# Shares in the order of their parts, the last E tile rounded ahead of y, and the last y in pieces: a fused two-layer kernel on one core

### What is the reference?

```python
out = einsum('hk,bskhg->bshg', softmax(weight), windows_of(x))      # x'
y = (sigmoid(x' @ w_gate) * (x' @ w_val)) @ w_out                   # 192 -> 1536 -> 192
h = y @ w_in
z = where(h > 0, h, exp(min(h, 0)) - 1) @ w_out2                    # 192 -> 2048 -> 192
```

### Which lines change?

In `share_mm`, UP takes kinds 0 and 2 of each tile first, and kind 1 of each tile after them; kinds 3 and 4 stay behind. Ahead of kind 0 it waits for `hi_done`, ahead of kind 1 for `lo_done`. LOW follows the same order. At the end, `full_product` takes kinds 0, 2 and 3 of E tiles 12 to 14 ahead of the wait for `lo_done`, and kinds 1 and 4 behind it; tile 15 keeps its order (3, 4, 0, 1, 2), with the wait for `hi_done` ahead of kind 3 and that for `lo_done` ahead of kind 4. ACT, at the start of a G phase behind an E phase, rounds E tile 15 first, then changes its table, takes the sigmoid of G tile 0, and only then copies y. DVE does its parts of y behind its multiplication of the tile, at tiles 0, 1 and 2 (2, 3 and 4 in block 1's G phase), cut into five pieces. The last y is taken by ACT at tiles 4 and 6 and split by DVE at tiles 5, 7, 8, 9 and 10.

```diff
@@ share_mm (PE)
-                kind = k % 3 if k < 3 * tiles else 3 + (k - 3 * tiles) % 2
-                share = shares[k // 3 if k < 3 * tiles else (k - 3 * tiles) // 2]
+                if k < 2 * tiles:
+                    share, kind = shares[k // 2], 2 * (k % 2)
+                elif k < 3 * tiles:
+                    share, kind = shares[k - 2 * tiles], 1
+                else:
+                    share, kind = shares[(k - 3 * tiles) // 2], 3 + (k - 3 * tiles) % 2
...
                 if rows is UP:
                     if kind == 0:
+                        pe.wait_ge(hi_done, share.done)
+                    if kind == 1:
                         pe.wait_ge(lo_done, share.done)
...
-                                          start=False, stop=share.last and kind in (2, 4))
+                                          start=False, stop=share.last and kind in (1, 4))
@@ the end (PE)
             for t in range(NE - 4, NE - 1):
                 share = e_tile_share(t, end + NE, y_acc)
+                pe.wait_ge(hi_done, share.done)
+                full_product(share, 0, False, False)
+                full_product(share, 2, False, False)
+                full_product(share, 3, False, False)
                 pe.wait_ge(lo_done, share.done)
-                for k in range(4):
-                    full_product(share, k, False, False)
+                full_product(share, 1, False, False)
                 full_product(share, 4, False, False).then_inc(share_done, 1)
             share = e_tile_share(NE - 1, end + NE, y_acc)
+            pe.wait_ge(hi_done, share.done)
+            full_product(share, 3, False, False)
             pe.wait_ge(lo_done, share.done)
-            full_product(share, 3, False, False)
             full_product(share, 4, False, True).then_inc(last_b_done, 1)
@@ take_y (ACT) is cut into take_y_a (L437) and take_y_b (L438)
@@ g_phase (ACT)
-                if prev == "E":
-                    set_table(ACT.Sigmoid, 2 * (n - 2) + 3)
...
                     if prev == "E" and t == 0:
-                        act.wait_ge(hid_done, base)
+                        hi_part(base, -1)
+                        set_table(ACT.Sigmoid, 2 * (n - 2) + 3)
+                    bend(base, t, ACT.Sigmoid, hid[2 * (t % 2)])
+                    if prev == "E" and t == 0:
                         take_y(base - NE, y_acc)
-                        hi_part(base, -1)
-                    bend(base, t, ACT.Sigmoid, hid[2 * (t % 2)])
@@ e_phase (ACT)
                     if aside == "last y" and t == 4:
                         act.wait_ge(val_done, BLOCKS * NG)
-                        take_y(base, y_acc, xs)
+                        take_y_a(base, y_acc, xs)
+                    if aside == "last y" and t == 6:
+                        take_y_b(y_acc)
@@ split_y (DVE): parts 0 to 4 are L589, L592, L596, L598, L601
@@ g_phase (DVE)
-                y_at = {None: NG, "G": 2, "E": 0}[prev]
+                y_from = z_acc if prev == "G" else y_acc
                 for t in range(NG):
-                    if y_at <= t < y_at + 3:
-                        split_y(t - y_at, n - 1, z_acc if prev == "G" else y_acc)
...
                     nc.vector.tensor_tensor(hidden[:, t % RING], hid[2 * (t % 2) + 1][:], curve[:, t % 2],
                                             ALU.mult).then_inc(hidden_done, 1)
+                    if t == {"E": 0, "G": 2}.get(prev):
+                        split_y(0, n - 1, y_from)
+                        split_y(1, n - 1, y_from)
+                    if t == {"E": 1, "G": 3}.get(prev):
+                        split_y(2, n - 1, y_from)
+                        split_y(3, n - 1, y_from)
+                    if t == {"E": 2, "G": 4}.get(prev):
+                        split_y(4, n - 1, y_from)
@@ e_phase (DVE)
-                    if aside == "last y" and 0 <= t - 4 < 3:
-                        split_y(t - 4, n + 1, y_acc, xs)
+                    if aside == "last y" and t in (5, 7, 8, 9, 10):
+                        split_y((5, 7, 8, 9, 10).index(t), n + 1, y_acc, xs)
```

More of the change, by code:

```diff
@@ L433, in split_x, with take_y_a, take_y_b, take_y @@
                 nc.scalar.copy(inp[:, 2 * c], mixed[:, c]).then_inc(x_hi, 1)
-            def take_y(done, acc, inp=ys):
+            def take_y_a(done, acc, inp=ys):
                 act.wait_ge(share_done, done)
                 nc.scalar.copy(inp[:, 0], acc[0][:]).then_inc(y_hi, 1)
+            def take_y_b(acc):
                 nc.scalar.copy(y_low[:], acc[1][UP]).then_inc(y_lowered, 1)
+            def take_y(done, acc):
+                take_y_a(done, acc)
+                take_y_b(acc)
             def take_z(base, n, acc=z_acc):
@@ L590, in split_y @@
                                             ALU.subtract).then_inc(y_free, 1)
+                if part == 1:
                     dve.wait_ge(y_lowered, n + 1)
@@ L593, in split_y @@
                                             ALU.add).then_inc(y_free, 1)
-                if part == 1:
+                if part == 2:
                     dve.wait_ge(y_free, 2 * (n + 1))
                     nc.vector.tensor_copy(y_sum[UP], y_sum[LOW]).then_inc(y_step, 1)
+                if part == 3:
                     dve.wait_ge(y_step, 3 * n + 1)
                     nc.vector.tensor_copy(inp[:, 2], y_sum[:]).then_inc(y_step, 1)
-                if part == 2:
+                if part == 4:
                     dve.wait_ge(y_step, 3 * n + 2)
```

### Where does the old version spend its time?

How to read it: one execution, slowest core, us unless ns; L and a number is a source line. 1 busy time by engine, 2 the same in 40 slices (tenths; PEclk the granted TensorE clock), 3 DMA queues, 4 the chain that set the end, 5 groups by cost and what they waited for, 6 DMA issues and landing times.

```text
span 1225.5 us, 27140 instructions
## 1 busy us (share of the span) xinstructions
PE 1205.6 (98%) x10220; PEld 962.3 (79%) x10220; DVE 923.1 (75%) x1503; ACT 627.4 (51%) x1083; POOL 84.9 (7%) x84
## 2 busy tenths in 40 slices
PE   5999999999999999999999999999999999999998
PEld 3887777877778777787777778777787777877786
DVE  7787777777777877778777787777777777777876
ACT  4555545454554545545455454554545555364554
POOL 3551001010010100101000010100101001010000
PEclk9999999999999999999999999999999999999999
DMA  6311101001010010100101000110101101001000
GB/s 200 90 35 36 31 18 34 30 17 30 17 34 30 17 30 17 40 24 17 30 18 46 17 23 24 34 30 17 34 15 32 30 17 34 30 17 30 18 2 25
DMA packets 14342, 39.09 MB, mean 32 GB/s; under 512 B 2288, under 2 KB 2288, under 8 KB 14320
## 3 DMA queue, kind: packets, MB, share of 16 engines
q1 hardware_dynamic: 14176, 38.78, 11.3%
q10 hardware_dynamic: 144, 0.01, 0.0%
HBM read 15.71 MB, written 6.29 MB: 18 GB/s over the span
## 4 chain that ended last, share of the span: by engine, by line
PE 95%; DVE 3%; ACT 1%; DMA 1%; issue 0%; SPq 0%; ACTq 0%; DVEq 0%
PE hid L219 53%; PE z_acc_a L250 14%; PE y_acc_a L250 10%; PE z_acc_b L250 9%; PE y_acc_b L250 7%; PE z_acc_a L262 1%; DVE mixed L560 1%; PE z_acc_b L262 1%; DVE h_split L582 0%; DVE hidden L619 0%; DVE hidden L643 0%; DMA ys<-ys 0%; DMA cw<-conv_w 0%; PE y_acc_a L273 0%; DVE below L640 0%
## 5 line engine op out<-in xcount | busy, mean ns | idle before, releaser
L219 PE MATMUL hid<-xs,gw 64*128 64x512 f32 x3240 | 622.8, 392 | 0.0
L219 PEld LDWEIGHTS hid<-xs,gw 64*128 64x128 f32 x3240 | 484.2, 184 | 72.8
L219 PE MATMUL hid<-ys,ew 64*128 64x512 f32 x2160 | 478.0, 393 | 0.0
L429 ACT CAST h_split<-hidden 128x512 fp32r<-128x512 f32 x448 | 276.9, 618 | 314.7 <-DVE hidden L619 284.2
L424 ACT ACTIVATE curve<-hid 128x512 f32<-128x512 f32 x448 | 265.9, 598 | 263.8 <-PE hid L219 263.2
L219 PEld LDWEIGHTS hid<-ys,ew 64*128 64x128 f32 x2160 | 359.7, 184 | 49.7
L582 DVE TENSOR_TENSOR h_split<-hidden,h_split 128x512 fp32r<-128x512 f32 x448 | 315.3, 704 | 63.8 <-ACT h_split L429 60.9
L619 DVE TENSOR_TENSOR hidden<-hid,curve 128x512 f32<-128x512 f32 x192 | 132.5, 690 | 115.5 <-PE hid L219 112.8
L250 PE MATMUL z_acc_a<-h_split,ew 64*128 64x512 f32 x720 | 193.0, 396 | 0.6 <-DVE h_split L582 0.6
L262 PE MATMUL z_acc_a<-h_split,ew 64*128 64x512 f32 x720 | 187.0, 392 | 0.0
L643 DVE SCALAR_TENSOR_TENSOR hidden<-hid,below 128x512 f32<-128x512 f32 x256 | 177.1, 692 | 8.8
(11 more groups left out here) (82 smaller groups left out, 942.5 us busy)
## 6 DMA issues: line engine op xcount, KB each, us to landing
x_in<-x_windows SPq DMA_DIRECT2D x16, 518.0 KB, 3.2
ys<-ys SPq DMA_DIRECT2D x32, 256.0 KB, 3.6
xs<-xs SPq DMA_DIRECT2D x32, 256.0 KB, 3.7
out<-z_out SPq DMA_DIRECT2D x16, 256.0 KB, 2.0
raw_g<-g_weights SPq DMA_DIRECT2D x12, 288.0 KB, 4.0
raw_e<-e_weights SPq DMA_DIRECT2D x8, 384.0 KB, 4.9
out<-z_out SPq DMA_DIRECT2D x16, 128.0 KB, 2.3
x_in<-x_windows SPq DMA_DIRECT2D x2, 259.0 KB, 2.8
```

The source lines that it names most:

```text
L219: return nc.tensor.matmul(acc[:], w[rows, at:at + P], inp[rows, features], start=s == 0, stop=s == HID - 1)
L429: nc.scalar.copy(h_split[:, t % RING, 0], hidden[:, t % RING]).then_inc(hi_done, 1)
```

### How fast was the old version?

| what | value |
|---|---|
| median of three executions | 1228.13 us (1227.71 to 1228.25) |
| the profiled execution | 1227.31 us |
| its span, first to last instruction | 1225.5 us |
| mean granted TensorE clock | 1.000 (2.4 GHz) |
| busy share: PE, DVE, ACT, POOL | 98%, 75%, 51%, 7% |

### What was expected?

PE, busy for 98% of the span, bounds the kernel, so only its stalls can be won: 2.5 + 3.35 + 0.20 - 0.07 + 0.91 = 6.9 us, 1228.13 to 1221.2 us. Range 1220.2 to 1224.6.

### What happened to the run time?

Run time went down by 0.57%.

| | before | after |
|---|---|---|
| median (6 executions each) | 1228.16 us | 1221.07 us (1220.55 to 1221.33) |
| ratio after / before | | 0.9943, 95% interval 0.993 to 0.9956 |
| profiled execution, span | 1225.5 us | 1218.7 us |

The change saves 7.1 us. The forecast was 1221.2 us.

A forecast was written before the change was run, and what follows sets the result against it.

The forecast's parts named there:

- E starts: Step 2 of each E phase: PE's stall for low parts of tiles 0 and 1 goes, 2.5 us.
- the first part: UP's products with high parts first, low parts wanted later: 2.5 us at E phase starts, 0.20 at the end.
- G starts: Step 1 of G phases: the wait for E tile 15's low part and its refill go, 14 x 0.24 = 3.35 us.
- the second part: ACT rounds E tile 15 ahead of the table load and y at each G phase start: gain 3.35 us.
- The end: Last E phase: tile 14's low part is wanted three slots later, gain 0.20 us.
- Last y in pieces: DVE splits the last y one piece to a tile, so tile 5's low part comes in time: gain 0.91 us.
- Block 1's G phase: y behind DVE's multiplication grows its backlog by 0.5 us: loss 0.07, bounds a gain of 0.57 and loss of 0.6.
- Waits at 0: The 448 added, already satisfied waits ahead of PE's weight loads cost 0, upper bound 0.10 us each.
- (A): One of the repeated E or G phase starts keeps or gets a stall: 1222.7 to 1223.7, or 1224.6; chance 0.13.
- (B): Added satisfied waits break weight loads' head start, 0.10 us each, 1266 us; chance 0.05 slower, 0.03 with a few ns.
- (C): DVE's backlog in block 1 shows in full, last y stalls elsewhere: 0.6 + 0.3, 1222.1; included in the forecast's 0.76.
- (D): PE waits for something that ends with the low part but isn't it, leaving 1228 us; chance 0.03.

The follow-up runs named there:

- e2: Changed kernel with the shares' old order and single wait and the old end put back, ACT and DVE as changed: 1224.37 us, ratio 0.9972.
- e3: Changed kernel, but UP waits for the low part ahead of kind 0 as before, not for the high part: 1229.50 us, ratio 1.0012.
- e1: Kernel before with only the new order and waits of the shares and last tiles, ACT and DVE as before: 1221.05 us, ratio 0.9944.
- f1: Changed kernel with ACT's and DVE's order in the G phases put back, shares and last y as changed: 1220.65 us.
- g2: Changed kernel with ACT's and DVE's old G-phase order, and block 1's last three y pieces at tiles 9 and 10: 1220.42 us.
- e4: Changed kernel with 8 more already met waits for each tile's share, 3552 in all: 1221.28 us.
- f3: Changed kernel with one more DVE copy ahead of E tile 1's low part in each of 15 E phases: 1221.41 us.
- f4: Changed kernel with two more DVE copies ahead of E tile 1's low part in each of 15 E phases: 1223.24 us.
- g1: Changed kernel with three more DVE copies ahead of E tile 1's low part in each of 15 E phases: 1228.36 us.

### Why was the prediction right?

It forecast 1221.2 from a sum of 6.9 us, and 7.1 us were won. The lost slots went down by 6.7 us behind the first 30 us, so the sum was right to 0.2. That the forecast median lies 0.13 from the measured one is partly luck, as the executions of either kernel spread over 0.7 to 0.8 us. By its own steps:

- **E starts**, 2.5 us by the first part: shown, by e2, where 2.45 of them are lost again in the turns when the shares are put back. e3 shows that the order doesn't do it without the second wait. Whether the second wait does it without the order stays open.
- **G starts**, 3.35 us, under the second part (ACT ahead of y): the amount was right, but not the account. The step itself said that "even the old time of 1109.92 would do"; e1 shows that it does, and f1 and g2 that ACT's new order adds nothing. The gain belongs to the first part, and the second would have had it alone (e2).
- **The end**, 0.20 us: 0.40 became 0.18. What is left are two late starts at the change to the 128-row matmuls, for which the profile names no releaser.
- **Last y in pieces**, 0.91 us: all of it is gone, but in company of the shares' order, which alone takes 0.34 of it (0.91 to 0.57 in e1; the column's 1.01 holds the 0.10 of that block's E start too). And the pieces alone would also have been enough: the 0.10 that e2 has in that phase is that E start.
- **Block 1's G phase**, a loss of 0.07: this is the mis-sized term. It lost 0.85 in place of 0.57, so 0.28 more. The forecast took DVE's backlog as 0.5 us and tile 4's low part at 75.9. The timeline of DVE in the changed kernel:

```profile
69.56 0.78 DVE L615 COPY y_sum<-y_sum 64x512 f32<-64x512 f32 x1
...
72.07 1.78 DVE L578 SCALAR_TENSOR_TENSOR mixed<-x_in,taps,mixed 128x512 f32<-128x512 f32 x1
...
75.63 0.68 DVE L600 TENSOR_TENSOR h_split<-hidden,h_split 128x512 fp32r<-128x512 f32 x1
```

It came at 76.31. The backlog itself was right: DVE begins the ten instructions that end with this low part at 68.84, 0.52 us later than the 68.32 of before. But they now take 7.47 us in place of 7.09, which the forecast put at nothing. The copy takes 0.78 us for 0.42 before and the tap 1.78 for 0.95, and others get shorter, as two taps do (0.68 for 0.91 and 0.74 for 1.18). POOL is at work for most of that time, and which of its instructions meet which of DVE's has changed; that this is the reason is likely, but no run shows it. Tile 4's high part is late too: the load for slot 1 waits for it (0.22 us), which costs some 0.1 with the refill, and slot 3, at 76.36, with its refill 0.74. All of it is lost in one step, and not in two. Against the old order with the new shares (e1, 0.16) the loss is 0.7 us.

- **Waits at 0**: shown by e4, to within 0.2 ns each.

Rivals: (A) did not come, although its thin margins were real: 0.1 us of DVE (f3) passes, 0.43 (f4) does not. (B) is excluded by e4. (C) is what happened in block 1's phase, at half the size feared; the last y did not move to another step. (D) is excluded by the waits that are gone.

### What carries over to other kernels?

Cut a wait at the operand, not at the tile: one more wait for each tile, with the products of the high part ahead of that of the low part, took 6.8 us (e1), and at the two places that recur no producing engine had to be reordered. Only the last y needed it, for 0.57 us. Before writing a second remedy for the same stall, work out whether the first one alone meets the deadline, because here the second one, y moved behind the multiplication, cost 0.7 us in a phase that had no slack (0.85 us lost there, 0.16 without it). And where another engine works beside the one that is reordered, as POOL does here until 80 us, look at durations as well as order: the copy and the tap took nearly twice as long when they came a microsecond later.

### What did the runs show of the hardware?

**A met wait is free on PE, at least in this stream.** e4's 3552 further waits, 936 of them instructions of their own, changed the median by 0.2 us, inside the spread, and cost no slot behind 95 us. The Trainium skill's 50 to 100 ns for a semaphore read (Advanced Engine Details and Errata, Network/Comms) is not seen as time of the matmul stream.

**A late weight load costs in two steps.** When it has lost its head start of one slot, the refill of 0.10 us is lost (f4), and the wait itself only counts from the time of the matmul (g1: 0.35 us over the beat, and 0.10 behind it).

**A subtraction on DVE can take half as long again beside POOL.** In e3 the 128x512 subtraction takes 1.08 to 1.10 us in place of 0.68 once in each of the 14 turns, when POOL's subtraction of 1.29 us is under way. Behind the first 80 us of e3 none takes as long without it. No run takes POOL's work away, so that it is the cause isn't shown.

**The first matmuls vary.** In the changed kernel and in f1 the same 22 matmuls behind 17.7 us, whose code is the same, took 3.58 and 4.44 us. The first row is the timeline of PE in the changed kernel:

```profile
17.70 3.58 PE L219 MATMUL hid<-ys,gw 64*128 64x512 f32 x22
```

and this is f1's:

```profile
17.73 4.44 PE L219 MATMUL hid<-ys,gw 64*128 64x512 f32 x22
```

The slots there are 0.43 us apart and then change to 0.23, at 19.4 us in the changed kernel and at 21.2 in f1. The windows view gives 1.00 (2.4 GHz) as the granted clock on both sides of it. By my estimate from the distances, 512 columns in 0.427 us would fit the lower level, 1.2 GHz, but no row here says so, and what changes stays open. It moves a span by up to 0.7 us, more than several of the differences above.
